# Expert weights, values and w_out loaded in memory rows of 2 KB

## The chip, the cores and the metric

The kernel runs on one core of a Trainium2 chip. The metric is the device time of one execution in microseconds; the time of a kernel is the median of its runs.

## The reference

Three blocks follow each other, all in f32. N is 4608 tokens, 512 wide; the mixture has 8 experts with 4 slots each and a hidden width of 1024.

```python
def sm_attn(qq, kk, vv):
    a = softmax(scale * qq @ kk.T)
    return a @ vv
p_packed = sm_attn(p, k, v)               # 8 batches x 8 heads, 32 packs
x = sm_attn(q, p_packed, p_packed)        # -> (4608, 512)

logits = x @ phi                          # (4608, 32)
slot_input = softmax(logits, axis=0).T @ x
slot_out[e] = relu(slot_input[e] @ w1[e]) @ w2[e]     # e = 0..7
x = softmax(logits, axis=1) @ slot_out

h = x @ w_in                              # (4608, 1024)
solu = h * softmax(h)
out = (layernorm(solu) * g_ln) @ w_out    # (4608, 512)
```

## The kernel before

Attention runs in four rounds of two batches (1152 tokens); round i loads k, v and q of its batches while the round before is still computed. The expert weights come as 16 pieces of 2 MB (8 of w1, 8 of w2) that are fetched early into places that come free, and the two expert layers run when the last round is done. Then w_in is folded into the slot outputs, and 36 tiles of 128 tokens pass the loop of the last block (hidden layer, softmax, layer norm, w_out). All loads and stores are issued by SyncE, on one queue, in program order; the order of the loads is fixed, and each waits only for its place to be free. TensorE goes through a fixed program as well and waits for each load by semaphore. In the memory layout before, a row of a weight piece is 4 KB, a row of v 8 or 10 KB (the two batches), a row of w_out 16 KB, and a row of k or q 2304 bytes.

Of the kernel before, what the change touches and what calls it, by code (L numbers as in the profile page):

```python
# [11 lines left out]
P = 128  # L12
# [3 lines left out]
DM = HEADS * HD  # L16
# [9 lines left out]
FC = FF // P  # L26
# [11 lines left out]
def build(nc, q, k, v, p, phi, w1, w2, w_in, w_out, g_ln, u_dram, out):  # L38
    ctx = ExitStack()
    with ctx:  # L40

        def sb(name, shape, dt=F32):
            return ctx.enter_context(nc.sbuf_tensor(name, shape, dt))

        def over(name, shape, dt, offset):
# [6 lines left out]
        wslots = sb("wslots", [P, 4, PLACE])  # L52
# [5 lines left out]
        kbuf, vbuf, qbuf, packs_flat, eT_flat, attn0_flat, attnT_flat, attn1_flat = (  # L58
            region[:, at[n]:at[n + 1]] for n in range(len(sizes)))
# [45 lines left out]
        places = [wslots[:, n, :] for n in range(3)] + [region[:, PLACE * n:PLACE * (n + 1)] for n in range(6)] + \  # L105
                 [w_in_place[:, :]]
        W_PLACE = [5, 0, 1, 2, 9, 3, 4, 6, 7, 8, 0, 1, 2, 9, 3, 4]
# [46 lines left out]
        def sem(name):  # L154
            return ctx.enter_context(nc.semaphore(name))

        k_in = [sem("k_in0"), sem("k_in1")]
        v_in = [sem("v_in0"), sem("v_in1")]
        q_in = [sem("q_in0"), sem("q_in1")]
        p_in = [sem("p_in0"), sem("p_in1")]  # L160
        phi_in, g_in, w_out_in, y_out0, y_out1 = (sem(n) for n in (
            "phi_in", "g_in", "w_out_in", "y_out0", "y_out1"))
# [33 lines left out]
        def wait(eng, s, value):  # L196
            if not isinstance(value, int) or value > 0:
                eng.wait_ge(s, value)
# [488 lines left out]
        def _(sp):  # L687
            def load_k(i, b):
                wait(sp, s1_done, 2 * (i - 1) + b + 1)
                src = k[i].rearrange("p (a b n) -> p a b n", a=PAIRS, b=2)  # L690
                sp.dma_start(kbuf.rearrange("p (a b n) -> p a b n", a=PAIRS, b=2)[:, :, b, :], src[:, :, b, :])\
                  .then_inc(k_in[b], 16)

            def load_v(i):
                wait(sp, pk_done, 2 * i)
                for b in range(2):
                    c = slice(0, 5 * DM) if b == 0 else slice(5 * DM, RT * DM)
                    sp.dma_start(vbuf[:, c], v[i][:, c]).then_inc(v_in[b], 16)

            def load_q(i, b):  # L700
                wait(sp, s2t_done, 4 * (i - 1) + 2 * b + 2)
# [4 lines left out]
            def load_weights(n):  # L706

                w = w1[n] if n < 8 else w2[n - 8]
                sp.dma_start(places[W_PLACE[n]].rearrange("p (c f) -> p c f", c=4), w.rearrange("c p f -> p c f"))\
                  .then_inc(w_slot_in[W_PLACE[n]], 16)  # L710

            def load_w_in(kc):
# [3 lines left out]
            load_k(0, 0)  # L716
            load_k(0, 1)
            load_v(0)
            load_q(0, 0)
            load_q(0, 1)  # L720
# [2 lines left out]
            sp.dma_start(p_all[:, 1:ROUNDS, :, :], p[1:ROUNDS].rearrange("i p a n -> p i a n")).then_inc(p_in[1], 16)  # L723
            load_k(1, 0)
            load_k(1, 1)
            sp.dma_start(wslots[:, 3, :], w_out).then_inc(w_out_in, 16)
            load_v(1)
            load_q(1, 0)
            load_q(1, 1)
            load_k(2, 0)  # L730
            load_k(2, 1)
            load_weights(1)
            load_v(2)
            load_q(2, 0)
            load_q(2, 1)
            load_k(3, 0)
            load_k(3, 1)
            load_weights(2)
            load_v(3)
            load_weights(3)  # L740
            load_q(3, 0)
            load_q(3, 1)
# [774 lines left out]
```

## Time and profile before

| what | before |
|---|---|
| median of 3 runs | 424.28 us (421.58 to 424.5) |
| profiled execution: time / span | 423.94 us / 422.1 us |
| TensorE busy (matmul) | 375.7 us, 89% of the span |
| VectorE, ScalarE busy | 276.3 us, 217.4 us |
| DMA | 48579 packets, 111.20 MB |
| chain that ended last | TensorE 73%, VectorE 9%, ScalarE 6%, issue 5%, DMA 3%, SyncE's queue 3% |

The chain is followed back from the last instruction: at each step to what released it, or to the instruction before it on its engine. "Issue" is time in which an engine waited for nothing that the profile shows. A packet is one contiguous row.

### The profile page before, as it was taken

The numbers are of one execution on the slowest core, as the hardware profiler recorded it, in microseconds if no ns is written. First come the engines' busy times: TensorE is split into PE (matmuls) and PEld (weight loads), VectorE is DVE, ScalarE is ACT, GpSimd is POOL, SyncE is SP. The second block draws the span as 40 slices with busy tenths as digits, with TensorE's granted clock in tenths as the row PEclk, the third lists the DMA queues.
The fourth block names the chain that finished last, engine by engine and source line by source line (L and its number), as shares of the span: only waits on it lengthen the run. The fifth ranks groups of instructions, "written<-read, shape, count | busy, mean of one in ns | idle before, by whom it ended". The sixth has DMA issues, their size and how long they took to land.

```text
span 422.1 us, 9688 instructions
## 1 busy us (share of the span) xinstructions
PE 375.7 (89%) x3600; PEld 276.2 (65%) x3600; DVE 276.3 (65%) x387; ACT 217.4 (52%) x362; POOL 107.9 (26%) x331
## 2 busy tenths in 40 slices
PE   6867798788857599798999999999999999999996
PEld 5635455554525224574787888888888888888885
DVE  2257288585583484503868888788887888878840
ACT  1527255462523012301757776676767767676641
POOL 0002323413341200001344423323333233332220
PEclk9989699998977589999999999999999999999999
DMA  7999999999885379990036677576675666666551
GB/s 290 396 403 405 394 411 392 414 400 403 303 343 197 115 262 408 408 395 13 2 124 221 231 247 244 175 238 241 223 240 204 222 221 232 226 203 239 205 198 50
DMA packets 48579, 111.20 MB, mean 263 GB/s; under 512 B 4128, under 2 KB 21664, under 8 KB 47392
## 3 DMA queue, kind: packets, MB, share of 16 engines
q1 hardware_dynamic: 48544, 110.71, 71.2%
q8 instruction: 25, 0.41, 0.4%
q14 instruction: 10, 0.08, 0.1%
HBM read 83.96 MB, written 26.74 MB: 262 GB/s over the span
## 4 chain that ended last, share of the span: by engine, by line
PE 73%; DVE 9%; ACT 6%; issue 5%; DMA 3%; SPq 3%; POOL 1%; ACTq 0%; DVEq 0%; POOLq 0%
PE ps L646 15%; PE ps L634 14%; PE ps L635 14%; PE ps L536 4%; PE ps L617 3%; DMA p_all<-p 3%; PE ps L274 3%; PE ps L374 2%; PE ps L561 2%; PE ps L329 2%; PE ps L579 2%; PE ps L401 1%; PE ps L322 1%; PE ps L258 1%; PE ps L296 1%
## 5 line engine op out<-in xcount | busy, mean ns | idle before, releaser
L634 PE MATMUL ps<-wo_hi,u_hi 128*128 128x512 f32 x288 | 112.2, 389 | 0.2 <-ACT u_hi L1088 0.2
L635 PE MATMUL ps<-wo_lo,u_hi 128*128 128x512 f32 x288 | 112.0, 389 | 0.0
L646 PE MATMUL ps<-wo_hi,u_lo 128*128 128x512 f32 x288 | 71.4, 390 | 0.9 <-DVE u_lo L1445 0.9
L646 PEld LDWEIGHTS ps<-wo_hi,u_lo 128*128 128x128 f32 x288 | 53.9, 188 | 12.5 <-DVE u_lo L1445 1.3
L634 PEld LDWEIGHTS ps<-wo_hi,u_hi 128*128 128x128 f32 x288 | 54.1, 188 | 11.8 <-ACT u_hi L1088 0.6
L635 PEld LDWEIGHTS ps<-wo_lo,u_hi 128*128 128x128 f32 x288 | 54.0, 188 | 11.2
L1416 DVE TENSOR_REDUCE st<-ps 128x1 f32<-128x1024 f32 x36 | 43.9, 1222 | 25.5 <-PE ps L617 25.5
L1101 ACT ACTIVATE wslots<-ps,st 128x1024 f32<-128x1024 f32 x36 | 40.2, 1118 | 30.8 <-DVE st L1416 30.8
L1106 ACT ACTIVATE wslots<-wslots,st 128x1024 f32<-128x1024 f32 x36 | 41.5, 1153 | 23.1 <-POOL st L894 23.1
L1426 DVE SCALAR_TENSOR_TENSOR wslots<-ps,wslots 128x1024 f32<-128x1024 f32 x36 | 44.1, 1224 | 9.2 <-ACT wslots L1101 4.8
L1445 DVE TENSOR_TENSOR u_lo<-wslots,u_hi 128x1024 fp32r<-128x1024 f32 x33 | 40.1, 1215 | 6.2 <-ACT u_hi L1094 6.2
L1434 DVE STREAM_TRANSPOSE wslots<-wslots 128x1024 f32<-128x1024 f32 x33 | 41.1, 1245 | 2.3
L823 POOL TENSOR_TENSOR region<-region,ssum 128x768 f32<-128x768 f32 x12 | 17.8, 1483 | 70.5 <-DVE ssum L1222 70.5
L1094 ACT ACTIVATE u_hi<-wslots 128x1024 fp32r<-128x1024 f32 x33 | 34.7, 1051 | 1.9 <-DMA wslots<-u_dram 1.9
L1114 ACT ACTIVATE wslots<-ps,st 128x512 f32<-128x512 f32 x36 | 24.8, 688 | 18.1 <-PE ps L646 18.1
L894 POOL TENSOR_TENSOR st<-st,consts 128x1 f32<-128x1 f32 x36 | 6.9, 191 | 91.9 <-DVE wslots L1426 91.9
L883 POOL CAST c_cur<-cT 128x128 fp32r (+1 forms) x36 | 11.9, 331 | 54.8 <-PE ps L579 53.0
L617 PE MATMUL ps<-gmat,c_cur 128*128 128x512 f32 x72 | 22.3, 394 | 0.5 <-DVE gmat L1411 0.5
L983 ACT ACTIVATE cT<-ps 128x384 fp32r<-128x384 f32 x12 | 5.9, 492 | 32.6 <-PE ps L401 32.5
L901 POOL TENSOR_TENSOR st<-st,consts 128x1 f32<-128x1 f32 x36 | 19.8, 551 | 2.8
L274 PE MATMUL ps<-region 128*32 128x64 f32 (+1 forms) x640 | 16.1, 238 | 3.5 <-issue 3.5
L933 ACT ACTIVATE region<-ps,nmax 128x576 f32<-128x576 f32 x16 | 11.8, 739 | 13.8 <-DVE nmax L1174 13.1
(151 smaller groups left out, 524.2 us busy)
## 6 DMA issues: line engine op xcount, KB each, us to landing
u_dram<-wslots SPq DMA_DIRECT2D x33, 512.0 KB, 2.7
wslots<-u_dram SPq DMA_DIRECT2D x132, 128.0 KB, 2.7
region<-w SPq DMA_DIRECT2D x8, 2048.0 KB, 8.7
wslots<-w SPq DMA_DIRECT2D x6, 2048.0 KB, 16.3
region<-k SPq DMA_DIRECT2D x8, 1152.0 KB, 13.2
region<-q SPq DMA_DIRECT2D x8, 1152.0 KB, 16.4
out<-wslots SPq DMA_DIRECT2D x36, 256.0 KB, 2.3
region<-v SPq DMA_DIRECT2D x4, 1280.0 KB, 12.0
```

Source lines behind the costliest of these rows:

```text
L274: last = nc.tensor.matmul(packed_out[b][32 * x:32 * x + 32, g * HD:(g + 1) * HD], packs_tok[r0:r0 + rows, t, g * P + 32 * x:g * P + 32 * x ...
L617: last = nc.tensor.matmul(ps[:, 2 * (x % 3) + f, :], c_cur[x % 2][:, :], g, start=True, stop=True)
L634: nc.tensor.matmul(ps[:, bank, :], u_hi[buf][:, fc, :], wo_hi[:, fc, :], start=fc == 0, stop=False)
L635: nc.tensor.matmul(ps[:, bank, :], u_hi[buf][:, fc, :], wo_lo[:, fc, :], start=False, stop=False)
L646: last = nc.tensor.matmul(ps[:, bank, :], u_lo[buf][:, fc, :], wo_hi[:, fc, :], start=False, stop=fc == FC - 1)
L1094: nc.scalar.activation(u_hi[x % 2][:, :, :].rearrange("p q (j r) -> p q j r", j=GB), u_ff[x % 3].rearrange("p (j q r) -> p q j r", j=GB, q ...
L1101: nc.scalar.activation(e_sb[x % 2], ps[:, b:b + 2, :].rearrange("p a b -> p (a b)"), ACT.Exp, bias=st[:, x % CYCLE, 0:1], accum_out=st[:, ...
L1106: nc.scalar.activation(sq_sb, u_sb[x % 3], ACT.Square, bias=st[:, x % CYCLE, 4:5], accum_out=st[:, x % CYCLE, 3:4]).then_inc(sq_ready, 1)
L1416: nc.vector.tensor_reduce(st[:, x % CYCLE, 0:1], ps[:, b:b + 2, :], AX.XY, ALU.max, negate=True)\
L1426: nc.vector.scalar_tensor_tensor(u_sb[x % 3], ps[:, b:b + 2, :].rearrange("p a b -> p (a b)"), 1.0, e_sb[x % 2], ALU.mult, ALU.mult, accum ...
L1434: nc.vector.transpose(u_blk[x % 2], u_sb[x % 3]).then_inc(blk_ready, 1)
L1445: nc.vector.tensor_tensor(by_chunk[0], u_ff[x % 3].rearrange("p (j q r) -> p q j r", j=GB, q=FC), by_chunk[1].bitcast(F32), ALU.subtract). ...
```

## The change

v, the weight pieces and w_out are cut into rows of 512 elements (2 KB). The bytes, the places in SBUF and the order of the loads are as before. v keeps its layout in memory and only the access pattern names shorter rows. The weights and w_out are also laid out anew in memory on the host, so that each slice of 512 columns of the 128 partitions lies together.

```diff
 def load_v(i):
     for b in range(2):
         c = slice(0, 5 * DM) if b == 0 else slice(5 * DM, RT * DM)
-        sp.dma_start(vbuf[:, c], v[i][:, c]).then_inc(v_in[b], 16)
+        sp.dma_start(vbuf[:, c].rearrange("p (t c) -> p t c", c=DM), v[i][:, c].rearrange("p (t c) -> p t c", c=DM))\
+          .then_inc(v_in[b], 16)

 def load_weights(n):
     w = w1[n] if n < 8 else w2[n - 8]
-    sp.dma_start(places[W_PLACE[n]].rearrange("p (c f) -> p c f", c=4), w.rearrange("c p f -> p c f"))\
+    sp.dma_start(places[W_PLACE[n]].rearrange("p (c f) -> p c f", c=8), w.rearrange("c p f -> p c f"))\
       .then_inc(w_slot_in[W_PLACE[n]], 16)

-sp.dma_start(wslots[:, 3, :], w_out).then_inc(w_out_in, 16)
+sp.dma_start(wslots[:, 3, :].rearrange("p (c f) -> p c f", c=8), w_out.rearrange("c p f -> p c f")).then_inc(w_out_in, 16)

 def in_rows(w):
-    return w.reshape(8, P, 4, 1024).transpose(0, 2, 1, 3)
+    return w.reshape(8, P, 8, 512).transpose(0, 2, 1, 3)

-"w_out": moe2_w_out.reshape(4, FC, 32, DM).transpose(0, 2, 1, 3).reshape(P, 4096),
+"w_out": moe2_w_out.reshape(4, FC, 32, DM).transpose(0, 2, 1, 3).reshape(P, 8, 512).transpose(1, 0, 2),
```

## Rows read from the trace of the kernel before

**Rows 1.** Chain of waits in order of time, 40 to 110 us: start, length, what.
```profile
42.78 3.07 issue
...
74.58 1.05 issue
...
82.66 0.71 issue
...
98.18 2.04 issue
```

**Rows 2.** DMA queues of the page: packets, MB, share of 16 engines.
```profile
q8 instruction: 25, 0.41, 0.4%
```

**Rows 3.** Busy time by stretch: length, engines, granted clock, DMA share, GB/s.
```profile
20.00:30.00 10.00, 6.46 (x170) 3.77 (x158) 4.90 (x10) 2.28 (x4) 0.00 (x0) 0.83 1.09 399
...
160.00:170.00 10.00, 10.00 (x142) 4.91 (x133) 3.14 (x2) 3.00 (x3) 0.00 (x0) 1.00 1.02 411
...
190.00:198.00 8.00, 6.52 (x101) 3.33 (x93) 1.68 (x3) 1.58 (x3) 0.53 (x2) 1.00 0.04 16
```

## The prediction

> Up to about 198 us the kernel runs a dependent chain of TensorE, VectorE and ScalarE steps, while the DMA engines stay full behind it because they fetch the expert weights ahead; from 198 us on the output loop is paced by TensorE and loads nothing that the change touches. In the first part the chain of waits names no load of v or of weights, but it has stretches called issue, in which TensorE stops in the middle of a group of matmuls with nothing left to wait for [rows 1]. The 25 packets on the instruction queue carry 0.41 MB, about 16 KB each, and move on the same engines as the data [rows 2]. I read the stops as code that arrives late because it queues behind data packets. The longest, 3.07 us, falls when v in rows of 8 and 10 KB should be in flight by the order of issue; 2.04 us falls among weights in rows of 4 KB; 1.05 and 0.71 us fall in mixed traffic.
>
> The change moves the same bytes in more, shorter packets. I estimate that the two long stops shrink to the 1 us of the short ones: 2.1 + 1.0 = 3.1 us off the path. What it adds: 20 to 30 us, mostly q, k and p in rows of 2.3 KB and less, ran at 399 GB/s, 160 to 170 us in rows of 4 KB at 411 [rows 3], so the 43.5 MB that change may move about 3% slower. In the weight stage that is about 1 us at the end of 36 us of transfers; the loads are over near 190 us, ahead of the last use after 191 us, so this should be hidden. The sum is 424.3 - 3.1 = 421.2 us.
>
> The strongest way to the other side is that rows of 2 KB run 10% slower than rows of 4 KB, so that the weights of the last second-layer steps land 3.6 us later and TensorE waits for most of that: about 427 us.
>
> I predict 421.0 us, with 416.8 to 425.2 as the range; chances: faster by over 1% 0.37, within 1% 0.52, slower by over 1% 0.11.

## The result and the profile after

The changed kernel takes 426.12 us (median of 20 runs, 422.53 to 429.34) against 423.91 us before (20 runs, 420.64 to 426.75). The ratio is 1.0053, with a 95% interval of 1.003 to 1.0075: half a per cent slower, clear of the measurement. The profiled execution has a span of 424.7 us, against 422.1. Runs of one kernel differ by some 6 us, and the longer ones have the lower mean granted clock of TensorE (0.94 to 0.97 of full speed), so times are also compared below among runs with a clock of at least 0.960, or under it.

First the stops of TensorE. These are lines of the chain of waits of the changed kernel, in order of time (start, length, what; "..." marks lines left out, here and below):

```profile
42.40 3.07 issue
...
73.33 1.05 issue
...
81.42 0.98 issue
...
97.21 2.04 issue
```

They answer to [rows 1]. Three of the four are as long as before to the hundredth of a microsecond and the fourth is longer (0.98 instead of 0.71 us); nothing was gained there. The DMA queues of the changed kernel (packets, MB, share of 16 engines):

```profile
q1 hardware_dynamic: 57632, 110.71, 72.6%
q8 instruction: 25, 0.41, 0.4%
```

The instruction queue is as in [rows 2]. The queue of the data has 57632 packets instead of 48544 (the kernel before), 9088 more. The 16 weight pieces account for 16 x 512 = 8192, w_out for 1024 - 128 = 896, together 9088. So nothing is left for v: its four rounds would have brought 4 x 128 x 9 = 4608 packets instead of 1024. The rows of v touch on both sides, in memory and in SBUF, and naming them shorter in the access pattern did not cut the transfers: the trace of the changed kernel still has 512 packets of 8 KB and 512 of 10 KB. The change that ran is that of the weights and of w_out.

Now the loads, as busy time by stretch of the changed kernel (length, engines, granted clock, DMA share, GB/s):

```profile
20.00:30.00 10.00, 6.65 (x227) 4.25 (x223) 5.52 (x12) 2.64 (x4) 0.00 (x0) 1.00 1.06 380
...
160.00:170.00 10.00, 10.00 (x142) 4.61 (x132) 3.56 (x2) 2.87 (x3) 0.00 (x0) 1.00 1.04 390
...
190.00:198.00 8.00, 5.95 (x98) 2.98 (x96) 0.58 (x2) 0.38 (x1) 0.00 (x0) 1.00 0.34 126
```

Against [rows 3] the weights come at 390 instead of 411 GB/s with the DMA engines full in both (a share of 1.04 and 1.02), and loads still run after 190 us. From 20 to 30 us w_out is loaded too, which moved in rows of 16 KB before. TensorE's timeline around the last pieces of w2, first in the kernel before and then in the changed one (start, length, line, operation, in brackets the idle time before it and what ended it):

```profile
148.34 3.39 PE L536 MATMUL ps<-region,slotT 128*32 128x512 f32 x16 [0.38 <-DVE slotT L1386]
...
185.04 1.96 PE L561 MATMUL ps<-w_in_place,mix 128*32 128x128 f32 x64
186.79 1.96 PE L561 MATMUL ps<-region,c_cat 128*32 128x128 f32 x64
...
191.31 1.96 PE L561 MATMUL ps<-region,mix 128*32 128x128 f32 x64
...
198.03 1.89 PE L617 MATMUL ps<-gmat,c_cur 128*128 128x512 f32 x6 [0.54 <-DVE gmat L1411]
```

```profile
148.65 3.50 PE L536 MATMUL ps<-region,slotT 128*32 128x512 f32 x16 [0.38 <-DVE slotT L1387]
...
185.46 1.96 PE L561 MATMUL ps<-w_in_place,mix 128*32 128x128 f32 x64
188.17 1.95 PE L561 MATMUL ps<-region,c_cat 128*32 128x128 f32 x64 [0.75 <-DMA region<-w]
...
193.51 2.25 PE L561 MATMUL ps<-region,mix 128*32 128x128 f32 x64 [0.62 <-DMA region<-w]
...
200.51 1.89 PE L617 MATMUL ps<-gmat,c_cur 128*128 128x512 f32 x6 [0.55 <-DVE gmat L1412]
```

The reader sees two new waits for a load, before the last two pieces of w2. From the first group of expert matmuls (L536) to the first of the hidden layer (L617) the stretch was 198.03 - 148.34 = 49.69 us and is now 200.51 - 148.65 = 51.86 us, 2.17 us longer. Up to the third piece from the end it is 0.11 us longer, then 0.96 us come before the next group, 0.82 us before the last and 0.28 us behind it. Ahead of the stretch the two profiles differ by 0.3 us and behind it by 0.1 us. The chain of waits of the changed kernel goes through the late piece:

```profile
172.17 0.94 PE ps L561 x25
173.11 20.26 DMA region<-w
193.38 0.14 issue
193.51 0.86 PE ps L561 x23
```

### The profile page after: what moved, and what is told of

Same layout as the page of the kernel before. It is cut to its first block, busy times and chain, and to the rows that moved or that the text cites. A ratio compares the mean times of both kernels' runs of the same rounds, so it can differ in the third digit from the quotient of the medians.

```text
span 424.7 us, 9688 instructions
## 1 busy us (share of the span) xinstructions
PE 378.0 (89%) x3600; PEld 278.3 (66%) x3600; DVE 276.5 (65%) x387; ACT 218.0 (51%) x362; POOL 108.0 (25%) x331
## 3 DMA queue, kind: packets, MB, share of 16 engines
q1 hardware_dynamic: 57632, 110.71, 72.6%
## 4 chain that ended last, share of the span: by engine, by line
PE 71%; DMA 8%; DVE 7%; ACT 5%; issue 5%; SPq 3%; POOL 1%; ACTq 0%; DVEq 0%; POOLq 0%
PE ps L646 15%; PE ps L634 14%; PE ps L635 14%; DMA region<-w 5%; PE ps L536 4%; PE ps L617 3%; DMA p_all<-p 3%; PE ps L274 3%; PE ps L374 2%; PE ps L329 2%; PE ps L401 2%; PE ps L322 2%; PE ps L258 1%; SPq L722 1%; PE ps L247 1%
## 5 line engine op out<-in xcount | busy, mean ns | idle before, releaser
L617 PE MATMUL ps<-gmat,c_cur 128*128 128x512 f32 x72 | 22.3, 394 | 0.5 <-DVE gmat L1412 0.5
L1175 DVE TENSOR_REDUCE nmax<-ps 128x1 f32<-128x576 f32 x16 | 11.4, 753 | 11.6 <-PE ps L247 11.6
```

Source lines behind the costliest of these rows:

```text
L617: last = nc.tensor.matmul(ps[:, 2 * (x % 3) + f, :], c_cur[x % 2][:, :], g, start=True, stop=True)
```

## Experiments

The theory was: rows of 2 KB lower the rate of loading by 5%, the six pieces of w2 that are fetched last come later by that, and TensorE waits for the last two. The rivals: the cost lies in w1 and w_out, further ahead; the new layout in memory, and not the length of a transfer, lowers the rate; short rows cost the engines something else. The stretch from L536 to L617 is called the expert stretch below. In the three executions where TensorE's list names no load in it, it took 49.69 to 50.05 us, so a difference of 0.3 us says little.

### w2 alone in short rows

```diff
-... "p (c f) -> p c f", c=4)
+... "p (c f) -> p c f", c=4 if n < 8 else 8)
 # in_rows: w1 as (8, P, 4, 1024), w2 as (8, P, 8, 512)
```

> The kernel before, with only the eight pieces of w2 in rows of 2 KB, laid out as in the change; w1, w_out and v as before. Theory (the row length sets the rate of the last six pieces, and TensorE waits for the last two of them): from 160 to 180 us about 388 GB/s instead of 410, TensorE waits for a load in the second layer before the last two pieces, the stretch from the first first-layer matmul to the first hidden-layer matmul is about 51.9 us instead of 49.7, and the kernel takes about 2.2 us (0.5%) longer than before. Rival (the cost lies in the front, in w1 and w_out): stretch about 49.7 us, time as before.

Measured: 425.14 us (12 runs), ratio 1.0031 (1.0001 to 1.0062). The rate from 160 to 180 us is 387 GB/s, the expert stretch 200.09 - 148.45 = 51.64 us. TensorE's timeline:

```profile
185.08 2.17 PE L561 MATMUL ps<-w_in_place,mix 128*32 128x128 f32 x64
187.76 1.96 PE L561 MATMUL ps<-region,c_cat 128*32 128x128 f32 x64 [0.52 <-ACT region L1079]
...
193.09 2.26 PE L561 MATMUL ps<-region,mix 128*32 128x128 f32 x64 [0.61 <-DMA region<-w]
```

The same two groups start late by nearly the same amounts. The first wait is put down to ScalarE, but the load that this group needs was issued at 167.20 us and landed 20.4 us later, at 187.6 us, just ahead of the group; it is the load again. So w2 alone brings nearly the whole longer stretch. The time rose by 1.4 us where 2.2 were expected, which lies within its interval.

### w2 back in long rows

```diff
-... "p (c f) -> p c f", c=8)
+... "p (c f) -> p c f", c=8 if n < 8 else 4)
```

> The changed kernel, with only the eight pieces of w2 put back to rows of 4 KB; w1 and w_out stay in rows of 2 KB. Theory (only the late pieces of w2 are on the path): 160 to 180 us near 410 GB/s, no wait of TensorE for a load in the second layer, stretch of the expert layers about 49.7 us, time within 0.3% of the kernel before. Rival (the cost lies in w1 and w_out in the front): time as with the change, 2.2 us above before.

Measured: 424.97 us (12 runs), ratio 1.0027 (0.9996 to 1.0059). By this interval alone it is inconclusive: it holds no change and the whole loss. Among runs of like clock the time is 422.8 us (5 runs) against 422.3 before, and 425.9 us (7 runs) against 425.1, so 0.4 to 0.8 us are left of about 2 us. In the profile the late loads come at 411 GB/s again, one listed wait for a load is left, and the expert stretch is 196.35 - 145.92 = 50.43 us:

```profile
184.58 1.96 PE L561 MATMUL ps<-region,c_cat 128*32 128x128 f32 x64
...
189.63 1.96 PE L561 MATMUL ps<-region,mix 128*32 128x128 f32 x64 [0.32 <-DMA region<-w]
```

So 1.4 of the 2.2 us are gone from the stretch; the expected "no wait" was missed. A load tells of its landing by sixteen signals, and the kernel waits for all of them: fifteen of the last piece's had come by 188.20 us, the last one at 189.49 us. One late part was enough for a wait with rows of 4 KB in w2, so the kernel had hardly any margin here. From 20 to 110 us this kernel and the changed one load at 394 GB/s, the kernel before and that with w2 alone at 401; whether the 0.4 to 0.8 us come from the short rows of w1 and w_out there stays open.

### Short transfers from the old layout

```diff
+for h in range(1 if n < 8 else 2):
+    f = slice(0, 1024) if n < 8 else slice(512 * h, 512 * h + 512)
-    sp.dma_start(places[W_PLACE[n]].rearrange("p (c f) -> p c f", c=4), w.rearrange("c p f -> p c f"))
+    sp.dma_start(places[W_PLACE[n]].rearrange("p (c f) -> p c f", c=4)[:, :, f],
+                 w.rearrange("c p f -> p c f")[:, :, f])
```

> The kernel before, its memory layout of w2 unchanged (rows of 4 KB lie together in memory), but each piece of w2 is fetched by two DMAs, one for each half of every row, so that each transfer is of 2 KB. Theory (the length of the single transfer sets the rate): as with w2 alone in short rows, about 388 GB/s from 160 to 180 us, waits before the last two pieces, about 2.2 us over before. Rival (the new layout in memory, slices of 256 KB instead of 512 KB, sets the rate): 410 GB/s, no wait, time as before.

Measured: 424.86 us (12 runs), ratio 1.003 (1.0 to 1.0061), 389 GB/s from 160 to 180 us, expert stretch 198.98 - 147.66 = 51.32 us, and a wait for the last piece:

```profile
192.26 1.96 PE L562 MATMUL ps<-region,mix 128*32 128x128 f32 x64 [1.32 <-DMA region<-w]
```

With the bytes of w2 lying where they lay before, transfers of 2 KB lower the rate as the change does. So the new layout is not needed for the lower rate. (This kernel also issues twice as many loads for w2, and of the two expected waits only the second is listed; the group before the last begins 0.27 us late.)

### w2 in rows of 1 KB

```diff
-... "p (c f) -> p c f", c=4)
+... "p (c f) -> p c f", c=4 if n < 8 else 16)
 # in_rows: w2 as (8, P, 16, 256)
```

> The kernel before, with only w2 in rows of 1 KB, laid out in the manner of the change. Theory (a fixed cost for each row on a DMA engine beside a time per byte): 410 GB/s with rows of 4 KB and 388 GB/s with rows of 2 KB give, as 16 engines, 160 and 84 ns a row; on the line through both a row of 1 KB takes 46.5 ns, 352 GB/s. The last six pieces and the last of w_in, 13.1 MB, then take about 37.2 us instead of 33.7 at 2 KB; stretch of the expert layers about 55.4 us, time about 5.7 us over before. Rival (a fixed loss in the change that has nothing to do with the row's length): as with 2 KB, 2.2 us over before.

Measured: 429.33 us (4 runs), ratio 1.0125 (1.0074 to 1.0175), 5.6 us above before. The rate is the one expected, 352 GB/s, and the waits before the last two pieces grow. Busy time by stretch, then TensorE's timeline:

```profile
160.00:180.00 20.00, 17.44 (x302) 9.85 (x298) 10.81 (x5) 6.07 (x5) 0.00 (x0) 1.00 1.10 352
```

```profile
191.81 1.95 PE L561 MATMUL ps<-region,c_cat 128*32 128x128 f32 x64 [2.43 <-DMA region<-w]
...
197.67 1.98 PE L561 MATMUL ps<-region,mix 128*32 128x128 f32 x64 [1.15 <-DMA region<-w]
```

The expert stretch is 204.40 - 149.97 = 54.43 us, 1 us less than expected and 4.7 us over before. All four runs had a clock under 0.960; against the runs of the kernel before in that group (425.1 us) the loss is 4.3 us, which is near the longer stretch. A loss that has nothing to do with the row's length is out.

### The whole change, but one late piece less

```diff
 for n in range(10, 16):
     sp.wait_ge(w_used, n - 8)
-    load_weights(n)
+    if n != 10:
+        load_weights(n)
```

> The changed kernel, all rows of 2 KB, but the first of the six late pieces of w2 (number 10 of the 16) is not fetched; the second layer uses what lies in its place, so this piece's product is left out of what the reference computes, and the work of the engines stays the same. Theory (the cost is that the last pieces land after TensorE wants them): 2.1 MB less in the late stream, 5.4 us at 388 GB/s, so everything behind it lands early in spite of short rows; no wait of TensorE for a load in the second layer, stretch of the expert layers 49.7 us as before the change, time within 0.3% of before. Rival (short rows cost the engines something else in this stretch, or in the front): rate still 388 GB/s and the time still about 2 us above before.

Measured: 425.07 us (12 runs), ratio 1.0006 (0.9973 to 1.0038) to the runs of the kernel before beside it, which had a median of 424.43 us. Among runs of like clock it is 422.8 us (5 runs) against 422.9 (6) and 425.6 us (7) against 425.1 (11). TensorE's list of waits in the stretch names no load:

```profile
PE ps L580 <- DVE mix L1408: 2.7, 4, 1.2
PE ps L562 <- DVE mix L1400: 1.3, 1, 1.3
```

The rate from 168 to 186 us is 388 GB/s, as low as with the change (386), and the expert stretch is 199.34 - 149.29 = 50.05 us. With loading as slow and only the queue shorter, the waits for loads are gone, and the time is that of before within its interval, which reaches from 1.1 us less to 1.6 us more. Short rows cost nothing else that this run can tell from noise.

### v really in rows of 2 KB

```diff
-sp.dma_start(vbuf[:, c], v[i][:, c]).then_inc(v_in[b], 16)
+sp.dma_start(v_t[:, t, :], v[i][t].rearrange("t p c -> p t c")).then_inc(v_in[b], 16)
 # v in memory as (ROUNDS, RT, P, DM); t is 0:5 or 5:9
```

> The kernel before, with v laid out in memory by blocks of 128 tokens, so that its rows are really 2 KB; nothing else changed. The prediction's reading (TensorE's code arrives late behind long data packets): the stop of 3.07 us in the middle of a group of matmuls near 43 us, where v is in flight, shrinks to about 1 us. Rival (that stop does not depend on the length of data rows): it stays at 3.07 us, as it did with the change. Packets on the queue of the data rise by 3584 if v is really cut, from 48544 to 52128.

Measured in a single run: 422.85 us, 52128 packets on the queue of the data as worked out, and in the chain of waits:

```profile
43.52 3.07 issue
...
82.22 0.71 issue
```

The stop of 3.07 us keeps its length, but this run can't say for it what it was meant to say. By the packets, v was not in flight there, in this kernel or in the kernel before: all data rows of those 3 us were of 2304 bytes, those of k or q, and no run changed these. The stop that did fall among v is the short one, at 82.66 us in the kernel before, and it has 0.71 us with v in rows of 8 and 10 KB and in rows of 2 KB alike.

## Why the prediction was wrong

The prediction was 421.0 us, 3 us faster; the kernel became 2.2 us slower (426.12 against 423.91 us, ratio 1.0053, interval 1.003 to 1.0075). Two steps failed: a gain of 3.1 us that did not come, and a price that was to be hidden and was not.

**The main cause.** The expert weights now move in rows of 2 KB, and with the DMA engines full they come at 389 instead of 409 GB/s. First the kernel before, then the changed one, from 160 to 180 us (length, busy time of the engines, granted clock, DMA share, GB/s):

```profile
160.00:180.00 20.00, 17.43 (x335) 10.60 (x329) 8.99 (x5) 5.64 (x4) 0.00 (x0) 1.00 1.02 409
```

```profile
160.00:180.00 20.00, 17.44 (x324) 10.31 (x316) 9.41 (x5) 5.94 (x4) 0.00 (x0) 1.00 1.05 389
```

The six pieces of w2, the weights of the second expert layer, that are fetched last, while the expert layers run, therefore land later, and TensorE, which before had no wait for a load there, waits for the last two of them. From the first expert matmul to the first matmul of the hidden layer the profile shows 51.86 us instead of 49.69, 2.17 us more, and the result is 2.2 us. With w2 alone in short rows the same stretch took 51.64 us. With one late piece not fetched, everything else as in the change and the loads as slow as with it (388 GB/s), it took 50.05 us, with no wait for a load and a time that can't be told from that of the kernel before (ratio 1.0006, interval 0.9973 to 1.0038). With w2 put back to 4 KB and the rest of the change kept, the stretch took 50.43 us; the time, 424.97 us with an interval from 0.9996 to 1.0059, does not settle by itself how much is left, but among runs of like granted clock it was 0.4 to 0.8 us above the kernel before. So w2 has most of the loss, and up to 0.8 us may belong to the other short rows.

**The gain that did not come.** The prediction took stops of TensorE of 3.07 and 2.04 us in the middle of groups of matmuls for code arriving late behind long data packets, and counted 3.1 us for their shrinking to 1 us. This step failed. The stops are 3.07 and 2.04 us after the change as well.

Its premise was wrong too. By the order of issue v, in rows of 8 and 10 KB, was to be in flight during the stop of 3.07 us. The DMA view of that stop in the kernel before, 42.78 to 45.85 us, says otherwise:

```profile
DMA packets 517, 1.18 MB, mean 385 GB/s; under 512 B 15, under 2 KB 15, under 8 KB 514
q1 hardware_dynamic: 514, 1.15, 100.5%
q8 instruction: 1, 0.02, 2.1%
q14 instruction: 2, 0.02, 1.6%
```

All 514 packets of the data are under 8 KB, 2.2 KB on average: these are rows of k or q, of 2304 bytes, and the last row of v had begun at 40.8 us. The stop that did fall among v was the shortest of the four, 0.71 us at 82.66 us, where 34 of 39 packets had 8 KB or more. With v laid out so that it really moves in rows of 2 KB, it was 0.71 us again, with all 130 packets under 8 KB. First the kernel before, then that with v cut, each during this stop:

```profile
DMA packets 39, 0.29 MB, mean 415 GB/s; under 512 B 5, under 2 KB 5, under 8 KB 5
```

```profile
DMA packets 130, 0.27 MB, mean 387 GB/s; under 512 B 0, under 2 KB 0, under 8 KB 130
```

The stop of 2.04 us did fall among weights in rows of 4 KB, and the change halved them (203 packets with 0.81 MB before, 377 with 0.78 MB after) without making it any shorter. In the six other kernels it was 2.30 to 2.34 us, with rows of 4 KB in w1 and with rows of 2 KB. So the length of the data rows does not set the length of these two stops; for the longest, with rows of 2304 bytes in flight in every kernel, no run tests it. Whether late code causes them is another question, and it stays open: in all eight kernels the same three packets of the instruction queues, one of 16 KB and two of 8 KB, follow each other inside the longest stop (the last two lines of the view of the longest stop), which speaks for code, while the last 1.2 us of the stop of 2.04 us have no such packet.

**The price of shorter rows, mis-sized.** The prediction saw the price, 3%, by comparing a stretch with rows of mostly 2.3 KB (399 GB/s) with one of 4 KB (411). In the first stretch a fifth of the bytes were rows of w_out, of 16 KB, which may have kept the rate up. From 43 to 50 us, where the kernel before moved data rows of 2304 bytes alone, it had 390 GB/s: the price of 5% stood in the trace before. Measured for w2 it is 5%: 409 against 389 GB/s. As time of one row on one of 16 engines this is 4096 x 16 / 409 = 160 ns and 2048 x 16 / 389 = 84 ns. If the time is a fixed part and a part in proportion to the bytes, the fixed part of a row is, as an estimate, about 2 x 84 - 160 = 8 ns. Rows of 1 KB, at 352 GB/s or 46.5 ns, give 2 x 46.5 - 84 = 9 ns, and with w2 in such rows the kernel took 429.33 us. Two half-row transfers from the unchanged layout ran at 389 GB/s too, so the shorter transfer lowers the rate without the new layout.
The Trainium skill, page "DMA: Bandwidth & Descriptors", section "Why small descriptors are slow (HBM only)", gives a fixed overhead of about 3 cycles a packet beside one cycle for 32 bytes. As an estimate from that page, by this overhead alone, 2 x 67 cycles against 131 would be 2.3% for the step from 4 to 2 KB; the direction agrees with this case, the measured 5% is twice as much, and the measurement decides.

**The delay that was to be hidden.** The prediction held that a delay of about 1 us would be hidden, because the loads were over near 190 us and the last use begins after 191 us. Both terms were off, the delay more than the margin. It read "over" from a mean of 16 GB/s in 190 to 198 us. But a load is there only with its last part: the kernel waits for sixteen signals of each load, and those of the last piece of w2 came from 188.54 to 190.47 us before the change and from 190.94 to 193.38 us after it. The DMA view of 150 to 200 us in slices of 1.25 us shows how the stream ends, first in the kernel before, then in the changed one:

```profile
GB/s 0 0 206 357 393 344 334 383 387 413 413 423 423 419 406 403 413 400 419 410 406 406 397 413 413 413 419 383 410 410 413 288 92 0 13 0 0 0 0 0
```

```profile
GB/s 264 2 105 301 387 347 292 283 360 410 403 397 390 387 388 382 396 382 385 388 390 395 377 387 388 380 392 383 383 387 387 383 406 274 105 10 13 0 0 0
```

Before, the stream falls from 413 to 288 to 92 GB/s, the last of these in the slice that begins at 190 us; after, the same fall stands two slices further right, 2.5 us later. (Its very end is a piece of w_in, issued behind w2 and used later.) The landing of the last piece of w2 in the kernel before is its issue at 166.2 us and the longest time to landing:

```profile
L709 SPq DMA_DIRECT2D region<-w x8: 368/368/4918, 91.0 to 166.2; - x8
DMA to landing us min/median/max: 7.2/16.3/24.3
```

So it landed at 190.5 us, and the matmuls that use it began at 191.31 us: the margin was 0.84 us. Counted from the first expert matmul, the change brought this landing from 42.13 to 44.73 us, 2.60 us later instead of 1 us, and so past the margin; the matmuls began at 193.51 us, just behind it. Of the 2.60 us, 0.9 us are there with the first of the six late pieces already, and why is not shown; the rest grows from piece to piece, at the lower rate. With w2 put back to 4 KB and the other short rows kept, TensorE still waited 0.32 us for the last piece at 411 GB/s. The way to the other side that the prediction named, the last weights landing late and TensorE waiting, is the one that happened; it only needed 5% instead of the 10% it was given.

Two smaller readings were off without an effect on the sum: the tensors that were to change have 45.1 MB by their sizes, not 43.5 (35.7 MB without v, which kept its rows), and the DMA engines were not full up to 198 us (their share was 0.21 from 130 to 140 us).

## What to carry to other kernels

Before lengthening or shortening rows, find the last load of a full stretch of DMA and its first use, and judge the margin by when the last part of that load has landed, not by a mean rate over the end; here the margin was 0.84 us and the delay 2.60 us. Take the price of a row length from a stretch that holds this length alone. Count the packets after such a change: here rows that touch on both sides kept moving as one, though the access pattern named them shorter. See what was in flight during a stop from the sizes of its packets and not from the order of issue; and a stop that the profile calls issue is no evidence for a mechanism until one of its supposed causes has been changed.

## What was not expected of the hardware

- A row carried, as an estimate from the rates, a fixed part of 8 to 9 ns on its DMA engine between 1 and 4 KB: 352, 389 and 409 GB/s with rows of 1, 2 and 4 KB.
- The longest stop of TensorE is the same to the hundredth of a microsecond in seven of eight kernels: 3.07 us near 43 us before and after the change, with w2 in any of its rows, and with v cut; only with one piece left out it was 3.33 us. The stop near 98 us is 2.04 us before and after the change and 2.30 to 2.34 us in the six others; that near 82 us is 0.71 or 0.98 us. The row length of w1, of w2 or of v does not go with these lengths.
- Executions of one kernel differ by more than this change, along with the granted clock of the whole execution. Of 29 runs of the kernel before, made beside the experiments, the 15 with a mean clock of at least 0.960 took 422.3 us on average, the other 14 took 425.1 us. The changed kernel has 424.55 us (11 runs) and 427.1 us (8 runs, without the longest of 429.34 us) in the same two groups, so the loss of about 2 us is in both.
